# Another order of all engines' calls in a fused top-k attention and MoE kernel: values and scores next to each other

### Which function is being tuned?

```python
def _attn_ref(q, k, v):
    scores = scale * np.matmul(q, k.transpose(0, 1, 3, 2))
    kth = np.partition(scores, -top_k, axis=-1)[..., -top_k:-top_k + 1]
    mask = scores >= kth
    scores = np.where(mask, scores, -1000000000.0)
    scores = scores - np.max(scores, axis=-1, keepdims=True)
    attn = np.exp(scores)
    attn = attn / (np.sum(attn, axis=-1, keepdims=True) + 1e-09)
    return np.matmul(attn, v).astype(np.float32)

def _moe_ref(x, w_in, w_out):
    h = x @ w_in
    sp = np.where(h > 20.0, h, np.log1p(np.exp(np.minimum(h, 20.0))))
    g = h * np.tanh(sp)
    return (g @ w_out).astype(np.float32)
```

### Which lines change?

The same calls stand in another order on SyncE, TensorE, ScalarE and GpSimd, and the rounds are cut at another place of the cycle, so the indices shift. On TensorE the neighbours differ. For all but the first and last rounds, with low_w left out and the letters T transposes, S scores, V values, t turn, u up, d down, a cycle of before is: V2 S V3 d2 u0 T4 u1 d3 t0 S t1 V4 T5 u2 S u3 d0 T6 t2 t3 V5 S d1 T7. The cycle of after is: t1 T1 u2 S V1 T2 u3 d0 S t2 d1 T3 V2 V3 S t3 d2 u0 T4 u1 d3 S V4 t0. The reciprocals on VectorE move within the search by INVERSE_AT (one entry for each duo of a block). VectorE's other calls stay. The diff, without the parts of ScalarE and SyncE, which follow the order of the others:

```diff
@@ -37,7 +37,7 @@
 XS, PS_, TS, LISTS = 3, 4, 4, 2
 
 
-INVERSE_AT = (49, 49, 51, 51)
+INVERSE_AT = (53, 49, 49, 55)
 PER = 22
 
 
@@ -530,42 +530,42 @@
 
             pe.wait_ge(ident_ready, 1)
             for m in range(FIRST_ROUND, BLOCKS + 1):
+                turn(m - 1, 1)
+                transposes(4 * m + 1)
+                low_w(12 * m + 7)
+                low_w(12 * m + 8)
+                low_w(12 * m + 9)
+                up(m - 1, 2)
+                scores(4 * m + 5)
+                low_w(12 * m + 10)
+                values(4 * m + 1)
+                transposes(4 * m + 2)
+                up(m - 1, 3)
+                low_w(12 * m + 11)
+                down(m - 1, 0)
+                scores(4 * m + 6)
+                low_w(12 * m + 12)
+                turn(m - 1, 2)
+                low_w(12 * m + 13)
+                down(m - 1, 1)
+                transposes(4 * m + 3)
                 values(4 * m + 2)
+                low_w(12 * m + 14)
+                low_w(12 * m + 15)
+                low_w(12 * m + 16)
+                values(4 * m + 3)
                 scores(4 * m + 7)
-                low_w(12 * m + 15)
-                values(4 * m + 3)
-                low_w(12 * m + 16)
-                low_w(12 * m + 17)
+                turn(m - 1, 3)
                 down(m - 1, 2)
                 up(m, 0)
                 transposes(4 * m + 4)
                 up(m, 1)
+                low_w(12 * m + 17)
                 down(m - 1, 3)
+                scores(4 * m + 8)
+                values(4 * m + 4)
                 turn(m, 0)
-                scores(4 * m + 8)
-                turn(m, 1)
-                values(4 * m + 4)
                 low_w(12 * m + 18)
-                low_w(12 * m + 19)
-                low_w(12 * m + 20)
-                transposes(4 * m + 5)
-                up(m, 2)
-                scores(4 * m + 9)
-                low_w(12 * m + 21)
-                up(m, 3)
-                low_w(12 * m + 22)
-                down(m, 0)
-                transposes(4 * m + 6)
-                turn(m, 2)
-                turn(m, 3)
-                low_w(12 * m + 23)
-                values(4 * m + 5)
-                low_w(12 * m + 24)
-                scores(4 * m + 10)
-                down(m, 1)
-                low_w(12 * m + 25)
-                transposes(4 * m + 7)
-                low_w(12 * m + 26)
 
         @block.scalar
         def _(act):
...
@@ -914,32 +914,32 @@
             pool.affine_select(out=ident[:, :], in_=ident[:, :], compare_op=ALU.not_equal, fill=1.0, base=0,
                                pattern=[[-1, P]], channel_multiplier=1).then_inc(ident_ready, 1)
             for m in range(FIRST_ROUND, BLOCKS + 1):
+                normalise(4 * m)
+                bounds(4 * m + 2)
+                guard(4 * m + 1)
+                split_in(8 * m + 16)
+                split_in(8 * m + 3)
+                split_in(8 * m + 4)
+                normalise(4 * m + 1, (0,))
+                split_in(8 * m + 17)
+                normalise(4 * m + 1, (1,))
+                guard(4 * m + 2)
+                split_in(8 * m + 5)
+                bounds(4 * m + 3)
+                normalise(4 * m + 2)
+                split_g(m - 1, 0)
+                split_g(m - 1, 1)
                 bounds(4 * m + 4)
-                split_in(8 * m + 16)
+                split_in(8 * m + 6)
                 guard(4 * m + 3)
-                split_in(8 * m + 6)
                 normalise(4 * m + 3)
                 split_g(m - 1, 2)
-                split_g(m - 1, 3)
+                bounds(4 * m + 5)
                 guard(4 * m + 4)
                 split_in(8 * m + 7)
-                bounds(4 * m + 5)
+                split_xT(m)
+                split_g(m - 1, 3)
                 split_in(8 * m + 10)
-                split_xT(m)
-                normalise(4 * m + 4)
-                split_in(8 * m + 11)
-                bounds(4 * m + 6)
-                guard(4 * m + 5)
-                normalise(4 * m + 5, (0,))
-                split_in(8 * m + 17)
-                split_in(8 * m + 12)
-                normalise(4 * m + 5, (1,))
-                split_in(8 * m + 13)
-                split_g(m, 0)
-                bounds(4 * m + 7)
-                guard(4 * m + 6)
-                normalise(4 * m + 6)
-                split_g(m, 1)
 
 
 def kernel(q, k, v, moe_w_in, moe_w_out):
```

More of the change, by code:

```diff
@@ L366, in _ @@
             for m in range(FIRST_ROUND, BLOCKS + 1):
-                next_k(4 * m + 7)
-                next_q(4 * m + 11)
[L369 to L379, removed]
+                next_k(4 * m + 5)
+                next_v(4 * m)
+                next_k(4 * m + 3)
+                next_q(4 * m + 8)
+                next_v(4 * m + 1)
+                next_q(4 * m + 9)
+                next_v(4 * m + 2)
+                next_v(4 * m + 3)
+                next_q(4 * m + 10)
+                next_k(4 * m + 8)
+                next_q(4 * m + 11)
+                store(m - 1)
+                next_k(4 * m + 6)
             sp.wait_ge(y_stored, 16 * stores(BLOCKS - 1))
@@ L678, in _ @@
             for m in range(FIRST_ROUND, BLOCKS + 1):
-                copy_g(m - 1, 3)
+                split_w(12 * m + 10)
+                drop(4 * m + 3, 0)
+                drop(4 * m + 3, 1)
+                copy_x(4 * m + 5, 0)
+                split_w(12 * m + 11)
+                copy_x(4 * m + 5, 1)
+                copy_low(12 * m + 9)
+                copy_pT(4 * m + 2, 0)
+                copy_low(12 * m + 10)
+                copy_pT(4 * m + 2, 1)
+                exp(4 * m + 3, 0)
@@ L680, in _ @@
+                split_w(12 * m + 12)
+                exp(4 * m + 3, 1)
+                mish(m - 1, 1)
+                split_w(12 * m + 13)
+                drop(4 * m + 4, 0)
+                copy_low(12 * m + 11)
+                copy_low(12 * m + 12)
+                copy_x(4 * m + 6, 0)
+                exp(4 * m + 4, 0)
                 split_w(12 * m + 14)
-                copy_x(4 * m + 6, 0)
+                copy_g(m - 1, 2)
                 copy_x(4 * m + 6, 1)
-                exp(4 * m + 4, 0)
@@ L684, in _ @@
                 split_w(12 * m + 15)
+                split_w(12 * m + 16)
                 drop(4 * m + 4, 1)
-                copy_low(12 * m + 13)
                 copy_pT(4 * m + 3, 0)
                 copy_pT(4 * m + 3, 1)
+                copy_low(12 * m + 13)
                 exp(4 * m + 4, 1)
-                split_w(12 * m + 16)
                 split_in(8 * m + 7)
+                copy_xT(m)
                 copy_low(12 * m + 14)
                 split_in(8 * m + 10)
-                copy_low(12 * m + 15)
@@ L695, in _ @@
-                copy_x(4 * m + 7, 0)
+                drop(4 * m + 5, 0)
                 split_w(12 * m + 17)
                 split_in(8 * m + 11)
-                copy_xT(m)
-                split_w(12 * m + 18)
[L700 to L707, removed]
@@ L708, in _ @@
-                exp(4 * m + 5, 1)
-                split_in(8 * m + 12)
-                mish(m, 0)
[L711 to L715, removed]
+                copy_g(m - 1, 3)
+                exp(4 * m + 5, 0)
+                drop(4 * m + 5, 1)
+                copy_x(4 * m + 7, 0)
+                copy_x(4 * m + 7, 1)
+                copy_low(12 * m + 15)
+                exp(4 * m + 5, 1)
@@ L716, in _ @@
+                copy_pT(4 * m + 4, 0)
+                copy_low(12 * m + 16)
+                copy_pT(4 * m + 4, 1)
+                drop(4 * m + 6, 0)
+                split_in(8 * m + 12)
+                copy_low(12 * m + 17)
+                drop(4 * m + 6, 1)
+                split_w(12 * m + 18)
+                exp(4 * m + 6, 0)
+                split_w(12 * m + 19)
+                exp(4 * m + 6, 1)
+                copy_low(12 * m + 18)
+                mish(m, 0)
                 copy_x(4 * m + 8, 0)
@@ L717, in _ @@
                 copy_x(4 * m + 8, 1)
+                split_w(12 * m + 20)
                 split_in(8 * m + 13)
-                copy_g(m, 1)
[L720 to L723, removed]
-                split_in(8 * m + 16)
-                split_w(12 * m + 21)
-                exp(4 * m + 6, 1)
+                copy_low(12 * m + 19)
+                copy_g(m, 0)
+                copy_y(m - 1)
+                split_w(12 * m + 21)
@@ L727, in _ @@
+                split_in(8 * m + 16)
+                copy_g(m, 1)
+                split_in(8 * m + 14)
+                copy_low(12 * m + 20)
                 copy_pT(4 * m + 5, 0)
                 copy_pT(4 * m + 5, 1)
[L729 to L736, removed]
@@ L737, in _ @@
-                mish(m, 1)
-                split_w(12 * m + 24)
-                split_in(8 * m + 17)
[L740 to L750, removed]
+                split_in(8 * m + 17)
```

### What does the profiler show before the change?

One profiled execution on the slowest core, in us unless ns is written; L12 is line 12 of the kernel. 1 busy time (PEld: TensorE's weight loads), 2 busy tenths in 40 slices (PEclk: granted clock), 3 DMA queues, 4 the chain that ended last, 5 costly groups with the idle time before them and its releaser, 6 DMA issues.

```text
span 744.2 us, 14811 instructions
## 1 busy us (share of the span) xinstructions
PE 714.8 (96%) x4952; PEld 560.7 (75%) x4952; DVE 686.8 (92%) x2376; ACT 581.9 (78%) x975; POOL 339.4 (46%) x554
## 2 busy tenths in 40 slices
PE   5578999999999999999999999999999999999998
PEld 2245687877787878878787877777788787878886
DVE  5999999999999999999999999999999999999300
ACT  4988979788887878888888787878797979797831
POOL 2345454545444444454545454444454444535533
PEclk9899999999999999999999999999999999999999
DMA  8441000023121000100210000003122000000000
GB/s 279 147 135 65 8 8 23 8 68 96 54 94 44 11 19 11 35 27 21 74 47 19 5 26 5 26 8 119 43 91 81 23 8 22 9 19 1 15 5 24
DMA packets 23404, 33.97 MB, mean 46 GB/s; under 512 B 2593, under 2 KB 11809, under 8 KB 23329
## 3 DMA queue, kind: packets, MB, share of 16 engines
q1 hardware_dynamic: 23328, 33.04, 13.7%
HBM read 28.31 MB, written 4.72 MB: 44 GB/s over the span
## 4 chain that ended last, share of the span: by engine, by line
PE 91%; ACT 4%; DVE 1%; DMA 1%; issue 1%; POOL 1%; SPq 0%; ACTq 0%
PE ps_y L523 19%; PE ps_u L481 18%; PE ps_o L459 10%; PE ps_s L412 10%; PE ps_s L431 9%; PE ps_y L527 9%; PE ps_u L486 9%; PE ps_u L512 4%; PE ps_o L452 1%; PE ps_s L408 1%; ACT p_sb L612 1%; ACT x_sb L596 1%; DVE top L789 1%; DMA pT<-w_in 1%; ACT p_sb L603 1%
## 5 line engine op out<-in xcount | busy, mean ns | idle before, releaser
L789 DVE MAX8 top<-p_sb 128x8 f32<-128x288 f32 x864 | 338.6, 443 | 0.0
L798 DVE MATCH_REPLACE8 p_sb<-top,p_sb 128x288 f32<-128x288 f32 x576 | 249.5, 440 | 0.0
L626 ACT ACTIVATE pT<-ps_s 128x512 f32<-128x512 f32 (+1 forms) x144 | 85.9, 651 | 66.8 <-PE ps_s L431 66.8
L909 POOL TENSOR_SCALAR p_sb<-p_sb,recip 128x576 f32<-128x576 f32 x144 | 106.8, 752 | 44.6 <-DVE recip L758 44.6
L596 ACT ACTIVATE x_sb<-ps_s 128x576 f32<-128x576 f32 x144 | 89.3, 647 | 46.0 <-PE ps_s L412 39.5
L481 PE MATMUL ps_u<-win_hi,xT_hi 128*128 128x512 f32 x288 | 117.6, 408 | 1.7 <-POOL xT_hi L868 1.5
L523 PE MATMUL ps_y<-w_hi,g_hi 128*128 128x512 f32 x288 | 116.3, 404 | 0.0
L481 PE MATMUL ps_u<-win_lo,xT_hi 128*128 128x512 f32 x288 | 112.7, 391 | 0.0
L523 PE MATMUL ps_y<-w_lo,g_hi 128*128 128x512 f32 x288 | 112.4, 390 | 0.0
L612 ACT ACTIVATE p_sb<-p_sb,shift 128x576 f32<-128x576 f32 x144 | 111.7, 776 | 0.2
L603 ACT ACTIVATE p_sb<-x_sb,neg_kth 128x576 f32<-128x576 f32 x144 | 108.0, 774 | 4.7 <-POOL neg_kth L894 4.5
(11 more groups left out here) (58 smaller groups left out, 987.5 us busy)
## 6 DMA issues: line engine op xcount, KB each, us to landing
v_sb<-v_in SPq DMA_DIRECT2D x32, 320.0 KB, 3.4
k_sb<-k_in SPq DMA_DIRECT2D x16, 288.0 KB, 3.2
q_sb<-q_in SPq DMA_DIRECT2D x69, 64.0 KB, 1.9
y_out<-y_sb SPq DMA_DIRECT2D x16, 256.0 KB, 2.0
g_tok<-w_in SPq DMA_DIRECT2D x5, 512.0 KB, 4.2
raw<-w_out SPq DMA_DIRECT2D x10, 256.0 KB, 4.3
pT<-w_in SPq DMA_DIRECT2D x3, 512.0 KB, 5.3
y_sb<-w_out SPq DMA_DIRECT2D x6, 256.0 KB, 2.6
```

The lines of the kernel that those rows point to most:

```text
L789: dve.max(top[:, s % LISTS, t, at:at + EIGHT], p_sb[:, s % PS_, t, HALF * half:HALF * half + HALF]).then_inc(found, 1)
L798: dve.match_replace(out=left, in_to_replace=top[:, s % LISTS, t, at:at + EIGHT], in_values=left, imm_value=NEG).then_inc(found, 1)
L909: pool.tensor_scalar(p, p, recip[:, s % TS, t:t + 1], 1.0, ALU.mult, ALU.mult).then_inc(p_ready, 1)
```

### What were the times without the change?

| | before |
|---|---|
| median of three runs | 747.67 us |
| the profiled execution | 745.99 us, span 744.2 us |
| TensorE (PE) busy | 714.8 us, 96% |
| VectorE (DVE) busy | 686.8 us, 92% |
| ScalarE (ACT) busy | 581.9 us, 78% |
| GpSimd (POOL) busy | 339.4 us, 46% |
| chain that ended last, share of PE | 91% |
| granted TensorE clock, mean | 0.995 |

### What was predicted before the run?

It took TensorE's calls as the path, with VectorE as full: 0.27 us a round over 18 rounds gives 4.9 us, of which VectorE might let only about 2 through; taking 3, it predicted 744.6 us, range 740.5 to 751.0.

### Did it help?

Run time went down by 0.6%.

The changed kernel takes 742.49 us (median of five runs, 741.36 to 743.85), the one before 747.25 us beside it: a ratio of 0.994, 95% interval 0.9923 to 0.9958. That is 4.8 us less (3.1 to 5.8 by the interval).

The account below looks back on a forecast made before the run.

Parts of the forecast that it names:

- An exit from scores or values: On TensorE: leaving half-width tiles costs 0.23 us into up or down, 0.15 into transposes or turn; 0.99 us a round becomes 0.60.
- An up or down behind transposes: On TensorE: costs 0.04 us more (1.85), at two places before and five after, plus 0.12 us a round.
- Net 0.27 us a round: TensorE's round: cheaper exits less the added cost behind transposes save 0.27 us, over 18 rounds 4.9 us.
- VectorE cannot follow a TensorE round of 37.9 us: If VectorE's long operation stays, TensorE gains only until its head start before the transposes is used up, about 2 us.
- 1.59 us operation: One VectorE max operation a round, beside a GpSimd subtraction, takes 1.59 us where the others take 0.73.
- The other 0.86 us: VectorE's long max operation: part of this 0.86 us was expected to go with GpSimd's new order.
- The new GpSimd order puts its subtractions elsewhere: On GpSimd beside VectorE: moved subtractions should remove part of the 0.86 us; total gain between 2 and 5 us, taken as 3.
- The later reciprocals as a danger: VectorE's reciprocals late for TensorE: 0.4 us a round more, 755 us; chance of slower by over 0.3%: 0.23.

### Why was the prediction right?

The kernel became 4.8 us faster, and the cause is the one that was forecast: TensorE, idle for no time in mid-kernel, pays for its order, and its round fell from 38.18 to 37.83 us. With values moved next to scores and ScalarE's list adjusted, in the kernel before and with nothing else changed, the round fell from 38.18 to 37.99 us and the kernel to 0.9948 of its time. With one such exit put back into the changed kernel (turn between scores and values) its round rose from 37.83 to 38.00 us and the kernel took 748.30 us. An exit is a change from scores or values, which use half of the array's rows or columns, to a call that uses all of them. Point by point:

- An exit from scores or values costs 0.23 us into up or down and 0.15 into transposes or turn; five exits become four, all cheap. Right: no 2.04 us down or up is left. One exit came dearer, 0.22 us into transposes, and a 0.03 us gap with it.
- An up or down behind transposes costs 0.04 us more, at five places instead of two. Right in size and number: 1.85 us at five places, though only three of them are behind transposes and two behind turn.
- Net 0.27 us a round, 4.9 us over 18 rounds. The size a round was too small: it is 0.35 in full rounds and 0.34 over the sixteen. What was left out is that a values call right behind another takes 1.09 us instead of 1.24. With it the extra costs of a round are 0.99 + 0.08 = 1.07 us before and 0.70 + 0.20 - 0.15 = 0.75 after, 0.32 us less; the remaining 0.03 is not accounted for. A values call costs 0.15 us more behind anything but values, behind scores too, and scores take 1.17 us everywhere. So "scores next to values" saves an exit, not an entry. That 4.9 us is so near to the measured 4.8 is in part luck: too little a round, over two rounds too many.
- "VectorE cannot follow a TensorE round of 37.9 us" while its 1.59 us operation stays, and so only 3 of the 4.9 us arrive. This step failed, and it's why 744.6 us was forecast and 742.49 came. With some 2 us less work a round on VectorE the kernel before still ran rounds of 38.18 us and the changed one 37.83. VectorE's own pace is 9.33 us a duo (the long operation starts at 407.49 us, the one before it at 398.16), 37.3 us a round. The other 0.86 us were a wait that the profile shows as busy time. In the kernel before:

```profile
406.50 0.61 POOL L883 CAST g_hi<-raw 128x512 fp32r<-128x512 f32 x1 [1.26 <-PE ps_y L527]
407.19 1.28 POOL L885 TENSOR_TENSOR g_lo<-raw,g_hi 128x512 fp32r<-128x512 f32 x1
```

  The subtraction ended at 408.47 us and VectorE's operation, started at 407.49, ended 0.61 us behind it, at 409.08. The subtraction follows a cast that had waited 1.26 us for TensorE's down call. So TensorE's pace sets when it comes, and the operation stretches by what VectorE is ahead: 37.3 + 0.86 is TensorE's 38.18. With values moved ahead of turn and ScalarE's list adjusted, TensorE's round was 0.19 us shorter and the operation shrank to 1.38 us, with VectorE's and GpSimd's lists unchanged:

```profile
408.47 1.28 POOL L885 TENSOR_TENSOR g_lo<-raw,g_hi 128x512 fp32r<-128x512 f32 x1
408.97 1.38 DVE L774 TENSOR_TENSOR p_sb<-x_sb 128x576 f32<-128x576 f32 x1
```

  It ended 0.60 us behind the subtraction there, and the 0.90 us operation of the changed kernel 0.62 us behind one. The Trainium skill, "SBUF — State Buffer", section "Who interferes with whom", says that a VectorE instruction with two SBUF inputs contends with a GpSimd instruction that reads SBUF. The times just given agree.
- "The new GpSimd order puts its subtractions elsewhere". True, the long operation is 0.90 us now, but it bought nothing: VectorE spends the time waiting for scores (0.25 us a round).
- The later reciprocals as a danger. They did nothing either way: with their old places the changed kernel's round was 37.82 us.

The sum: sixteen rounds give 5.45 us, the end gives 0.44 back, which leaves 5.0 us; the medians differ by 4.8. This takes the starts as equal. In the two traces the start is 1.5 us later after, and how the starts compare in the median executions is not shown.

What the change had to do beside TensorE's list is seen from the swap alone: with values ahead of turn on TensorE and ScalarE's list as it was, the kernel took 747.67 us, no gain, because ScalarE waited for turn's result and scores then for ScalarE.

### What carries over to other kernels?

When an engine's busy share is full, price its calls by what stands ahead of them: the same call at two durations in the chain of waits is a cost of the neighbour, and a reordering's gain can be added up from such pairs (here 0.32 us a round against 0.35 measured). Reorder the lists of the engines that follow along with it, and look at the first round too, where a call that waits holds up those behind it and the idle time can be followed by a lower clock. Before counting a second full engine as a limit, look for an operation of one form with two durations: if the long one ends a fixed time behind another engine's operation, it may be a wait that shrinks when the pace allows. Taking work from the engine that seems to be the limit settles it in one run.

### What did the runs show of the hardware?

- TensorE's full-width work behind half-width work (scores on 64 rows, values on 64 columns) costs 0.15 to 0.23 us (an up or down 2.04 us against 1.81), values behind anything but values 0.15 (1.24 against 1.09). The Trainium skill, "TensorEngine Tiling (Array Packing)", section "Tiling Modes", says that changing the mode drains the engine. The trace agrees in that the extra time stands at every way out of half width, from full width into values and from scores into values; that it is a drain no run shows, and a cost of entering scores could not be seen, as scores never follow scores here.
- The granted clock fell after idle time in the first round. With turn between scores and values in the changed kernel TensorE stood idle for 2.41 us, and the clock was 0.89 from 80 to 85 us and 0.77 from 85 to 90, a mix of 1.2 and 2.4 GHz; a values call took 2.33 us there, 1.24 at 2.4 GHz. In the changed kernel the idle time at this place was 1.16 us and the clock stayed at 1.00.
- The start scatters. The granted clock from 40 to 60 us was 1.00 (2.4 GHz throughout) in the profile of before and 0.83 in that of after. With less work on VectorE the kernel before had 0.74 and 0.83 from 20 to 60 us, transposes(7) began at 104.03 instead of 100.80 us, and that execution took 749.22 us where the median of that kernel is 746.37. TensorE was busy 12 to 16 of each 20 us there. From 100 to 700 us all eight profiles show 1.00, and the rounds of one order of TensorE's calls agree to 0.03 us. The kernel before took 745.9 to 749.9 us from one execution to another. How much of that is the clock of the start is not shown, since only one of its executions was profiled, and the mean clock does not order them (0.990 at 746.72 us, 0.993 at 749.69). It is a reason to compare rounds rather than spans.
